# The store that fills the y rows of missing tiles, issued by SyncE in the routing stage in place of ScalarE among the first tiles

## Chip, cores and metric

One core of a Trainium2 chip runs the whole program. The metric is the device time of one execution in microseconds; lower is better. The kernel before was timed in three runs, and one further execution of it was profiled.

## What is computed

The reference is a local attention, followed by a mixture of experts with the two best of eight experts per token, followed by a dense layer with a maximum over three products. All in float32.

```python
def reference(...):
    attn_out = _attn_ref(q, k, v, mem_k, mem_v)          # B=4, H=8, S=768, head 64; chunks of 32 keys
    x = attn_out.transpose(0, 2, 1, 3).reshape(3072, 512)
    x = _moe_ref(x, w_gate, w_noise, noise, w1, w2)
    return _moe2_ref(x, w1, w2, w3, w_out)               # max of three products, then w_out

def _moe_ref(x, w_gate, w_noise, noise, w1, w2):         # 8 experts, 512 -> 1024 -> 512
    noisy_logits = x @ w_gate + log1p(exp(x @ w_noise)) * noise
    top2 = the two largest of noisy_logits per token; top2_w = their softmax
    for e in range(8):
        for k in range(2):
            mask = top2[:, k] == e
            h = np.maximum(x[mask] @ w1[e], 0.0)
            out[mask] += top2_w[mask, k, None] * (h @ w2[e])
```

## The kernel before

The program is written engine by engine: each engine has its own block of instructions, and semaphores order them. It runs through four stages.

**Attention**, 24 blocks of 128 tokens (`U`). Each normalized block `xa` is split into two planes of 16 bits (`planes`, ScalarE) and stored by SyncE to the DRAM tensor `x_rows` (`store_x`). These stores count up the semaphores `x_stored`.

**Routing.** VectorE picks the two best experts per token, ranks the pairs by expert, and TensorE builds the table `tokidx`: for every row of every tile the token that stands there. Each expert gets whole tiles of 128 rows. There are at least 48 tiles in use and room for 55 (`T`). Whether the last seven (`SURE` = 48 up to `T`) are used depends on the data. GpSimd's gathers begin when the table is there (`r_done`) and all x stores have landed.

**Tiles.** For every tile: GpSimd gathers 128 rows of `x_rows` into `xg`; SyncE issues a DMA transpose into `xTp` (`transpose_x`, line 417); VectorE joins the planes (`x_join`, 1032) and after ScalarE's rounding makes the low part `xTL` (1037). TensorE multiplies with the first weights (`up`) in three products, high by high, high by low and low by high. The result `H_ps` is split into planes by ScalarE (`first_planes`, 698) and VectorE (`second_planes`, 1043), transposed by a DMA that SyncE issues (`transpose_h`, 428), joined (`h_join`, 1049), put through the relu by ScalarE and split again (`hTL`, 1054). TensorE multiplies with the second weights (`down`), and ScalarE copies `Y_ps` to `ys` and stores it to the DRAM tensor `y_rows` (`y_out`, 704 and 706). TensorE's order is `up(t + 2)`, `down(t)`. VectorE's order in one step is `second_planes(t + 2)`, `hT_low(t + 1)`, `xT_low(t + 3)`, `x_join(t + 4)`, `h_join(t + 2)`, so `up(t + 3)` stands behind `second_planes(t + 2)`. Beside this the weights of the next expert are loaded in pieces of 512 KB by GpSimd (506), rounded by ScalarE (740) and split by GpSimd (512), in the first steps of each expert.

**Last stage.** Each token's two y rows are gathered from `y_rows` by their slots and weighed; then come the three products, their maximum, and the last product. TensorE has the longest share.

Since a tile above 48 may be missing, its rows of `y_rows` would hold nothing. One large store, DRAM to DRAM, fills rows 6144 to 7039 with bytes of the weights (`filler`, 896 rows of 2 KB, 1792 KB), before any of these tiles is stored. Its semaphore `y_filled` is waited for by ScalarE before the tiles from 48 on (773) and by GpSimd before the first gather of y rows (572). In the kernel before, ScalarE issues the filler at line 764, behind `y_out` of tile 1 and ahead of its loop over the tiles 2 to 47:

```python
filler = weights.rearrange("n p c -> (n p c)")[0:(ROWS - SURE * P) * D].rearrange("(r d) -> r d", d=D)
act.dma_start(y_dram[SURE * P:ROWS, :], filler).then_inc(y_filled, 16)
```

SyncE's order around the routing stage is: the first 22 x stores, two weight loads (`load_first(4)`, `load_first(5)`), the last two x stores (each waits for its planes), then `transpose_x(0, ...)`, which waits for the first gather.

Of the kernel before, what the change touches and what calls it, by code (L numbers as in the profile page):

```python
# [17 lines left out]
P = 128  # L18
# [6 lines left out]
D = H * DH  # L25
# [18 lines left out]
ROWS = T * P  # L44
# [15 lines left out]
SURE = TOPK * U // 2 * 2  # L60


def build(nc, qT, kW, vW, wgn, noise, weights, out):
    x_dram = nc.dram_tensor("x_rows", (N, 2 * D), U16, kind="Internal").ap()
    y_dram = nc.dram_tensor("y_rows", (ROWS, D), F32, kind="Internal").ap()

    with ExitStack() as ctx:
        def sem(name):
            return ctx.enter_context(nc.semaphore(name))
# [28 lines left out]
        def xp(u):  # L98
            return x_front[:, u] if u < 2 * XG else x_last[:, u - 2 * XG]
# [225 lines left out]
        y_filled = sem("y_filled")  # L325
# [23 lines left out]
        def _(sp):  # L349
# [19 lines left out]
            def store_x(u):  # L369
                sp.wait_ge(x_planes, u + 1)  # L370
                sp.dma_start(x_dram[u * P:(u + 1) * P, :], xp(u).rearrange("p two c -> p (two c)")
                             ).then_inc(x_stored[u // XG], 16)
# [31 lines left out]
            load_first(5)  # L404
            for u in range(U - 2, U):
                store_x(u)

            def transpose_x(t, r, j, first=False, third=False):
                if third:
                    sp.wait_ge(x_third_landed, 16)  # L410
                else:
                    sp.wait_ge(xg_landed[j], 16 * (r + 1))
                sp.sem_inc(sp_waited, 1)
                if not first:
                    sp.wait_ge(x_joined, t - 1)
                sp.sem_inc(sp_waited, 1)
                sp.dma_start_transpose(out=xTp[j][:], in_=x_third if third else xg[j][:]
                                       ).then_inc(xT_landed[j], 16)
# [203 lines left out]
        def _(act):  # L622
# [137 lines left out]
                high_due(2 + j)  # L760
                y_out(j, 0, j, True)

            filler = weights.rearrange("n p c -> (n p c)")[0:(ROWS - SURE * P) * D].rearrange("(r d) -> r d", d=D)
            act.dma_start(y_dram[SURE * P:ROWS, :], filler).then_inc(y_filled, 16)
            with act.Fori(0, (SURE - 2) // 2) as i:
                for j in range(2):
                    t = 2 * i + 2 + j
# [747 lines left out]
```

## Time and profile before

| | us |
|---|---|
| three runs: median | 1165.17 |
| lowest and highest | 1164.61, 1170.48 |
| the profiled execution | 1168.71 |
| its span, first to last instruction | 1167.1 |
| TensorE matmul busy | 1112.0 (95%) |
| VectorE, ScalarE, GpSimd busy | 591.8, 382.6, 412.5 |
| DMA: bytes moved | 165.72 MB, 142 GB/s in the mean |

The profile gives every instruction's start and length. Engines are PE (TensorE), PEld (its weight loads, beside the matmuls), DVE (VectorE), ACT (ScalarE), POOL (GpSimd) and SP (SyncE); a q behind a name (SPq, ACTq) is the engine's sequencer, which issues the DMAs. Attention lies in the first 105 us of the span, routing up to 130 us, the tiles up to 750 us, and the last stage behind that. DMAs issued by SyncE run on queue q1, those of ScalarE on q10, those of GpSimd on q0.

### The profile page before, as it was taken

To read this page: it belongs to the slowest core of one execution; us is meant where nothing else is said; L and a number is where in the kernel's file an instruction comes from. 1 tells how busy PE (TensorE), PEld (TensorE's weight loads), DVE (VectorE), ACT (ScalarE), POOL (GpSimd) and SP (SyncE) were. 2 spreads that over 40 slices of the span, in tenths; PEclk is the share of its full clock that TensorE was granted. 3 is DMA by queue.
4 is the path that set the end of the run, shared out by engine and by line. 5 is a ranking of instruction groups with operands and counts; after the bars stand their busy time and mean duration, and the time that the engine had idled before them with its cause. 6 is when DMAs were issued, how large, how long until landed. Compare 5 with 4: busy or idle time off the path is not lost.

```text
span 1167.1 us, 22010 instructions
## 1 busy us (share of the span) xinstructions
PE 1112.0 (95%) x6635; PEld 928.5 (80%) x6636; DVE 591.8 (51%) x708; ACT 382.6 (33%) x533; POOL 412.5 (35%) x396
## 2 busy tenths in 40 slices
PE   7996997799999999999999999599999999999998
PEld 6885876688888888888888888488888888888887
DVE  5887863556674654745547566543522314142120
ACT  4776133334343442533444343211111112111111
POOL 5440164436364372553646456422110202010000
PEclk9998899899999999999999999799999999999999
DMA  9889479758677587675767768422111101110001
GB/s 342 275 282 344 99 160 191 204 135 209 162 199 198 130 205 168 167 202 124 200 180 198 193 161 207 127 73 54 54 55 37 54 37 55 54 37 19 19 10 63
DMA packets 217205, 165.72 MB, mean 142 GB/s; under 512 B 178528, under 2 KB 180192, under 8 KB 217120
## 3 DMA queue, kind: packets, MB, share of 16 engines
q1 hardware_dynamic: 191728, 87.61, 29.4%
q0 software_dynamic: 17744, 61.61, 19.6%
q10 hardware_dynamic: 7680, 15.73, 3.7%
q8 instruction: 40, 0.66, 0.2%
q14 instruction: 13, 0.11, 0.0%
HBM read 95.19 MB, written 28.31 MB: 106 GB/s over the span
## 4 chain that ended last, share of the span: by engine, by line
PE 86%; DMA 6%; issue 2%; DVE 2%; POOL 1%; ACT 1%; SPq 1%; POOLq 0%; DVEq 0%; ACTq 0%
PE A_ps L1307 9%; PE A_ps L1309 8%; PE A_ps L1308 8%; PE H_ps L1307 8%; PE H_ps L1308 7%; PE H_ps L1309 7%; PE Y_ps L1308 7%; PE Y_ps L1307 7%; PE Y_ps L1309 7%; DMA hTp<-hp 4%; PE O_ps L1229 2%; PE S_ps L1204 2%; PE X_ps L1309 1%; PE X_ps L1308 1%; PE C_ps L1309 1%
## 5 line engine op out<-in xcount | busy, mean ns | idle before, releaser
L512 POOL TENSOR_TENSOR wL<-raw,wH 128x1024 f32 (+1 forms) x65 | 167.7, 2580 | 128.0 <-ACT wH L740 118.6
L1307 PE MATMUL H_ps<-wH,xTH 128*128 (+1 forms) x424 | 166.9, 394 | 16.3 <-DVE xTL L1037 16.2
L1307 PE MATMUL A_ps<-x2TH,wH 128*128 128x512 f32 (+1 forms) x456 | 175.5, 385 | 2.9 <-DVE x2TL L1115 2.9
L1049 DVE COPY hc<-hTp 128x2048 uint16<-128x2048 uint16 x55 | 110.8, 2015 | 125.2 <-DMA hTp<-hp 124.9
L1309 PE MATMUL A_ps<-x2TH,wL 128*128 128x512 f32 (+1 forms) x456 | 173.2, 380 | 0.0
L1308 PE MATMUL A_ps<-x2TL,wH 128*128 128x512 f32 (+1 forms) x456 | 173.2, 380 | 0.0
L1307 PE MATMUL Y_ps<-wH,hTH 128*128 x424 | 165.3, 390 | 2.5 <-issue 1.9
L1309 PE MATMUL H_ps<-wH,xTL 128*128 (+1 forms) x424 | 165.5, 390 | 0.0
L1308 PE MATMUL H_ps<-wL,xTH 128*128 (+1 forms) x424 | 165.5, 390 | 0.0
L1309 PE MATMUL Y_ps<-wH,hTL 128*128 x424 | 165.0, 389 | 0.0
L1308 PE MATMUL Y_ps<-wL,hTH 128*128 x424 | 165.0, 389 | 0.0
L1123 DVE TENSOR_TENSOR hm<-hm,A_ps 128x512 f32<-128x512 f32 x36 | 24.7, 687 | 200.4 <-ACT hm L797 200.4
L1043 DVE COPY hp<-H_ps 128x1024 uint16<-128x1024 uint16 x55 | 67.2, 1221 | 102.0 <-PE H_ps L1309 101.7
L1307 PEld LDWEIGHTS H_ps<-wH,xTH 128*128 128x128 f32 x424 | 80.0, 189 | 37.0 <-issue 20.7
L1307 PEld LDWEIGHTS A_ps<-x2TH,wH 128*128 128x128 f32 x456 | 86.6, 190 | 18.9 <-issue 1.9
L698 ACT COPY hp<-H_ps 128x1024 uint16<-128x1024 uint16 x54 | 54.7, 1012 | 137.0 <-PE H_ps L1309 89.9
L1309 PEld LDWEIGHTS A_ps<-x2TH,wL 128*128 128x128 f32 x456 | 86.5, 190 | 16.4
L1308 PEld LDWEIGHTS A_ps<-x2TL,wH 128*128 128x128 f32 x456 | 86.6, 190 | 15.4
L1307 PEld LDWEIGHTS Y_ps<-wH,hTH 128*128 128x128 f32 x424 | 79.6, 188 | 19.6 <-issue 3.2
L1309 PEld LDWEIGHTS H_ps<-wH,xTL 128*128 128x128 f32 x424 | 79.9, 188 | 16.7
L1308 PEld LDWEIGHTS H_ps<-wL,xTH 128*128 128x128 f32 x424 | 80.0, 189 | 16.2
L1309 PEld LDWEIGHTS Y_ps<-wH,hTL 128*128 128x128 f32 x424 | 79.6, 188 | 16.6
(216 smaller groups left out, 1613.9 us busy)
## 6 DMA issues: line engine op xcount, KB each, us to landing
raw<-weights POOLq DMA_DIRECT2D x66, 512.0 KB, 4.6
y_rows<-ys ACTq DMA_DIRECT2D x53, 256.0 KB, 2.5
vS<-vW SPq DMA_DIRECT2D x24, 520.0 KB, 4.5
qs<-qT SPq DMA_DIRECT2D x24, 256.0 KB, 5.5
out<-raw SPq DMA_DIRECT2D x24, 256.0 KB, 2.0
kB<-kW SPq DMA_DIRECT2D x12, 446.0 KB, 5.9
x_rows<-x_front SPq DMA_DIRECT2D x16, 256.0 KB, 8.3
raw<-weights SPq DMA_DIRECT2D x6, 512.0 KB, 5.6
```

Source lines behind the costliest of these rows:

```text
L512: pool.tensor_tensor(wL[:, bass.ds(at, CH)], src, wH[:, bass.ds(at, CH)].bitcast(F32), ALU.subtract).then_inc(w_split, 1)
L698: act.copy(hp3[:, :, 0:F // 2], H_bits[j][:, :, 0:F // 2]).then_inc(h_first, 1)
L1043: dve.tensor_copy(hp3[:, :, F // 2:F], H_bits[j][:, :, F // 2:F]).then_inc(h_second, 1)
L1049: dve.tensor_copy(hc[:].bitcast(U16).rearrange("p k (c two) -> p two k c", two=2), hTp[:].rearrange("p (two k) c -> p two k c", two=2)).th ...
L1123: dve.tensor_tensor(hm[f % 2][:], hm[f % 2][:], a[:, 1], ALU.max).then_inc(max_ab, 1)
L1204: last = mm(S_ps[j][64 * c:64 * c + 64, 2 * hp + g, :], qD[j][:, hp, k], kB[b % 2][:, hp, at:at + KEYS], start=True, stop=True)
L1229: last = mm(O_ps[64 * c:64 * c + 64, head // HP, (head % HP) * VC:(head % HP + 1) * VC], pD[j][:, 4 * hp + 2 * c + h], vS[u % NB][:, hp, c ...
L1307: mm(out_, xH, wH_, start=first, stop=False)
L1308: mm(out_, xH, wL_, start=False, stop=False)
L1309: return mm(out_, xL, wH_, start=False, stop=last)
```

## The change

The filler is issued by SyncE, behind its last x store and ahead of its first transpose. ScalarE issues it no more. The bytes, the rows and the semaphore are the same, and so are both waits for it.

```diff
@@ -404,6 +404,8 @@
             load_first(5)
             for u in range(U - 2, U):
                 store_x(u)
+            filler = weights.rearrange("n p c -> (n p c)")[0:(ROWS - SURE * P) * D].rearrange("(r d) -> r d", d=D)
+            sp.dma_start(y_dram[SURE * P:ROWS, :], filler).then_inc(y_filled, 16)
 
             def transpose_x(t, r, j, first=False, third=False):
                 if third:
@@ -760,8 +762,6 @@
                 high_due(2 + j)
                 y_out(j, 0, j, True)
 
-            filler = weights.rearrange("n p c -> (n p c)")[0:(ROWS - SURE * P) * D].rearrange("(r d) -> r d", d=D)
-            act.dma_start(y_dram[SURE * P:ROWS, :], filler).then_inc(y_filled, 16)
             with act.Fori(0, (SURE - 2) // 2) as i:
                 for j in range(2):
                     t = 2 * i + 2 + j
```

## Rows read from the trace of the kernel before

**Rows 1.** The page, part 1 (busy us by engine) and part 4 (chain by engine).
```profile
PE 1112.0 (95%) x6635; PEld 928.5 (80%) x6636; DVE 591.8 (51%) x708; ACT 382.6 (33%) x533; POOL 412.5 (35%) x396
...
PE 86%; DMA 6%; issue 2%; DVE 2%; POOL 1%; ACT 1%; SPq 1%; POOLq 0%; DVEq 0%; ACTq 0%
```

**Rows 2.** Waits, TensorE, 140 to 235 us: us in total, times, longest us.
```profile
PE H_ps L1307 <- DVE xTL L1037: 16.2, 4, 10.9
```

**Rows 3.** Windows: length, busy PE, PEld, DVE, ACT, POOL, PEclk, DMA share, GB/s.
```profile
116.00:130.00 14.00, 14.00 (x102) 14.00 (x101) 13.03 (x37) 1.26 (x2) 0.00 (x0) 0.74 0.00 1
...
211.30:214.30 3.00, 2.93 (x7) 2.38 (x8) 2.15 (x1) 1.86 (x3) 2.23 (x1) 0.50 1.02 220
214.40:217.40 3.00, 3.00 (x14) 2.45 (x14) 1.87 (x2) 1.51 (x2) 2.23 (x3) 1.00 0.39 122
214.00:700.00 486.00, 485.91 (x2137) 400.43 (x2136) 289.91 (x223) 193.40 (x232) 244.81 (x197) 1.00 0.71 177
```

**Rows 4.** The filler: its issue in the timeline, and its DMA (KB, us to landing).
```profile
180.55 0.65 ACTq L764 DMA_DIRECT2D y_rows<-weights  x1
...
y_rows<-weights ACTq DMA_DIRECT2D x1, 1792.0 KB, 8.7
```

**Rows 5.** DMA, 182 to 185 and 185 to 188.6 us: queue packets, MB, share; issues, landing.
```profile
q10 hardware_dynamic: 160, 1.18, 107.5%
...
xTp<-xg SPq DMA_TRANSPOSE x1, 17.7
...
q10 hardware_dynamic: 27, 0.92, 76.0%
...
xg<-x_rows,ix POOLq DMA_INDIRECT x1, 17.6
hTp<-hp SPq DMA_TRANSPOSE x1, 19.5
```

**Rows 6.** Timeline, SyncE's sequencer, 181 to 200 us: start us, us, instruction.
```profile
181.58 1.23 SPq L417 DMA_TRANSPOSE xTp<-xg  x1
187.41 10.83 SPq L428 DMA_TRANSPOSE hTp<-hp  x1
```

**Rows 7.** Landing, 215 to 700 us, of 44 each: xTp, hTp, xg, in this order.
```profile
DMA to landing us min/median/max: 2.7/2.8/4.7
...
DMA to landing us min/median/max: 3.6/5.1/8.4
...
DMA to landing us min/median/max: 3.3/4.4/7.3
```

**Rows 8.** DMA queues, 189 to 204 us: packets, MB, share of 16 engines.
```profile
q1 hardware_dynamic: 2702, 0.68, 77.2%
q0 software_dynamic: 290, 1.00, 42.1%
```

**Rows 9.** Chain of waits, 184 to 216 us: start us, us, what.
```profile
187.41 19.53 DMA hTp<-hp
...
208.18 1.21 DVE hp L1043
...
210.54 0.69 DVE xTL L1037
```

**Rows 10.** Timeline of VectorE and TensorE around the long wait.
```profile
183.00 3.15 DVE L1049 COPY hc<-hTp 128x2048 uint16<-128x2048 uint16 x1 [4.03 <-DMA hTp<-hp]
...
200.12 0.39 PE L1309 MATMUL Y_ps<-wH,hTL 128*128 x1
211.37 0.79 PE L1307 MATMUL H_ps<-wH,xTH 128*128 x1 [10.87 <-DVE xTL L1037]
```

**Rows 11.** Timeline of SyncE's issues, 104 to 140 us, and chain from 126 us.
```profile
106.06 0.96 SPq L371 DMA_DIRECT2D x_rows<-x_last  x2
133.95 3.43 SPq L417 DMA_TRANSPOSE xTp<-xg  x2
...
130.22 1.26 POOL xg L527
...
131.78 3.57 DMA xg<-x_rows,tokidx
135.50 3.95 DMA xTp<-xg
```

## Prediction

> **What bounds the kernel now.** I read the totals first: TensorE is busy 95% of the span and holds 86% of the chain that ended last, transfers 6% [rows 1]. So a change pays only where it removes a stretch in which TensorE stands still, or loses where it makes one. Next I read the waits of TensorE over the first tiles, from 140 to 235 us: four waits for `xTL`, 16.2 us in all, and one of them is 10.9 us [rows 2]. From 214 to 700 us the matmul row is filled for 485.91 of 486 us at the full clock [rows 3]. What the first tiles lose is therefore not made up later: from 214 us on a tile takes as long as its matmuls, and a loss ahead of that shifts everything behind it.
>
> Where does the one long wait come from? The filler store is issued by ScalarE at 180.55 us and lands 8.7 us later [rows 4]. The transfers by queue show its bytes on q10: 1.18 MB in packets that start in 182 to 185 us, 0.92 MB in 185 to 188.6 us [rows 5] (some 0.26 MB of the first figure is the ordinary y store issued just ahead). SyncE's x transpose, issued at 181.58 us, needs 17.7 us to land; the h transpose issued at 187.41 needs 19.5 us and the gather issued in the same stretch 17.6 us [rows 5, 6]. From 215 to 700 us, over 44 of each, the longest are 4.7, 8.4 and 7.3 us, with medians of 2.8, 5.1 and 4.4 us [rows 7]. From 189 to 204 us the transpose queue q1 moves only 0.68 MB in 15 us while its packets fill 77% of the engines' time [rows 8]. So there is one slow stretch of transfers in the trace; it starts under the filler and outlasts it by some 16 us. The chain of waits runs through it: the h transpose, 19.53 us, then VectorE's steps to `xTL` at 210.54 us [rows 9], and TensorE, whose last matmul began at 200.12 us and took 0.39 us, goes on at 211.37 us [rows 10].
>
> **The change part by part.** *Removed from among the tiles: the filler.* On ScalarE the issue is 0.65 us at 180.55 us; the next ScalarE instruction waited for a transfer anyway, so that part is worth nothing. What counts are its packets. Without them I let the h transpose issued at 187.41 us land like the 44 later ones, after 5.1 us in the median, at most 8.4 us. From its landing (206.94 us: 187.41 + 19.53) to the matmul at 211.37 us passed 4.43 us: join, second half planes, `hTL`, `xTL` on VectorE. With 5.1 us TensorE's operand is there at 187.41 + 5.1 + 4.43 = 196.9 us, with 8.4 us at 200.2 us. TensorE finishes the work ahead at 200.12 + 0.39 = 200.5 us. So the wait is gone in both cases, by a margin of 3.6 or 0.3 us. The gain is 211.37 − 200.51 = 10.86 us. The x transpose ahead of it starts behind an h transpose whose join VectorE begins at 183.00 us [rows 10]; even with 4.7 us it is there by 188 us.
>
> *The clock.* While TensorE idled, its granted clock fell to half (1.2 of 2.4 GHz). From 211.3 to 214.3 us 7 matmuls were issued at 0.50, in an equal stretch behind it 14 at 1.00 [rows 3]. Half of 3.0 us, 1.5 us, was lost there and comes back too if the wait goes.
>
> *What is late next.* With the transfer back at 5.1 us the next tile's matmuls are wanted some 10.9 us later, at 211.4 us. Its h transpose can be issued 2.5 us after the first landed (208.18 + 1.21 − 206.94 us by the chain), at 195.0 us, and needs 8.4 + 4.43 us at worst: 207.9 us, in time. The other three waits in [rows 2], 16.2 − 10.9 = 5.3 us together, lie ahead of the filler and stay. I leave 0 to 3 us for a short wait that appears where the long one was: weight loads still run beside these transposes.
>
> *Added: one issue on SyncE at 107.0 us.* The last two x stores are issued from 106.06 to 107.02 us, and SyncE's next issue is at 133.95 us, where it waits for a gather [rows 11]. 0.65 us in a hole of 26.9 us costs nothing; nothing of SyncE is queued ahead of its time, since the filler waits for nothing. Its transfer stands behind the x stores in SyncE's own queue, so `x_stored` isn't held up by it. From 116 to 130 us the transfer share is 0.00 and 1 GB/s moves [rows 3]: the hole is 14 us. The filler needs between 5.6 us (its packets' time, 183 to 188.6 us [rows 5]) and 8.7 us (issue to landing [rows 4]); begun at 116 us it ends at 121.6 to 124.7 us. The first gather is issued at 130.22 us and the one on the chain at 131.78 us [rows 11]. So the cost is nothing, with 5.5 us to spare; if the cover were gone, all of 5.6 to 8.7 us would lie ahead of tile 0. The unknown is whether the slow stretch belongs to the filler's wake and comes along: bounds 0 and 14 us (a gather at 17.6 in place of 3.57 us), and I take 0, because the engines stand empty for 5.5 us or more in between. The later waits for `y_filled`, on ScalarE and GpSimd, are far behind either place: nothing.
>
> The Trainium skill (DMA: Bandwidth & Descriptors, Issuing engines are not separate DMA queues) says that transfers of all issuing engines run on the same 16 engines and interleave. By that rule the move from ScalarE's to SyncE's queue is worth nothing by itself, and all of the effect comes from the time of issue; the trace agrees as far as it goes, since a filler on q10 held up transposes on q1 [rows 5].
>
> *Sum.* Profiled execution: 1168.71 − 10.86 − 1.5 = 1156.4 us. That execution was 3.5 us above the median of the three runs (1165.17). If those 3.5 us lie in this very wait, the change brings every run to 1156.4; if they lie elsewhere, the median becomes 1165.17 − 12.4 = 1152.8. I take a point between: **1155.0 us**, own range 1151.5 to 1159.
>
> **The rivals.**
>
> *A, the wake is not the filler's.* The filler's own packets are gone by 188.6 us, and what follows until 205 us is a collision of two transposes, two weight loads and a gather, which would come anyway. Then only the filler's packets are saved: the x transpose starts at 183 instead of 188.6 us, and the wait shrinks by up to 5.6 us. Result 1165.2 − 5.6 = 1159.6 us, up to 1163 if only part is saved. For it: the slow packets are seen after the filler's last. Against it: such collisions recur with each expert's weights, and in 486 us none took an h transpose over 8.4 us. The Trainium skill (same page, Queues, rings and completion order) says an engine takes turns between queues packet by packet; by that rule nothing but the filler's own time could be charged to it, which is this case A. The trace speaks against so short a reach, but doesn't exclude it.
>
> *B, the wait only shrinks for want of slack.* The transposes land normally, but the chain h transpose, join, planes, `xTL` is nearly as long as a tile's matmuls, and waits of 3 to 6 us are spread over the next tiles. Result 1165.2 − 12.4 + 3 to 6 = 1156 to 1159 us.
>
> *C, nothing.* Something else made that one execution slow there (the three runs spread over 5.9 us), and the median has no such wait: 1165 us.
>
> *D, slower: the wake travels.* The filler leaves the engines slow, not for a time but until they have served other work. Then the gather at 131.78 us takes 17.6 instead of 3.57 us, and the first x transpose on the chain 17.7 instead of 3.95 us [rows 5, 11]. If only the gather is hit, +14.0 − 12.4 gives +1.6 us; with both, +27.8 − 12.4 = +15.4 us, 1180 us. It decides for slower by over 0.5% once more than 18.2 us are lost ahead of tile 0. Against it: the idle stretch ahead of the gather.
>
> **How the numbers follow.** Forecast 0.68, A 0.12, B 0.10, C 0.06, D 0.04. 0.5% is 5.8 us, about what a measurement of this kernel can tell from no change, so faster means below 1159.3 us. That holds for the forecast, for B and for a small part of A: 0.79. Within 0.5%: most of A, C and the mild half of D, 0.18. Slower: 0.03. The range takes in the forecast's and B's: 1151.5 to 1160.5 us.
>
> **What would show it.** In the changed kernel's trace: 1.8 MB on q1 in large packets between about 116 and 122 us, no transfer in flight at 130 us, and the gather near 3.6 us (else D). Between 180 and 215 us no h transpose over 8.4 us (else A), TensorE's longest wait for `xTL` under 3 us (else B), and the clock at 1.00 throughout. The stretch from 214 us to the end should keep its length and move forward by 10 to 13 us. The forecast is wrong if an equally long wait stands at tile 6, or a new one ahead of tile 0.

## The result, and the profile after

| | before | changed |
|---|---|---|
| median of 20 runs each, us | 1167.62 | 1159.81 |
| lowest and highest | 1161.97, 1174.16 | 1155.53, 1167.26 |
| the profiled execution | 1168.71 | 1159.86 |
| its span | 1167.1 | 1158.3 |

The ratio of the changed kernel to the one before is 0.9943, with a 95% interval of 0.9927 to 0.9959: 5.7 per thousand faster, or 6.7 us. The sum in the prediction gave 12.4 us, and its forecast of 1155.0 us lay 10.2 us below the median then known (1165.17). Two later comparisons of the same pair gave 0.9958 (0.9930 to 0.9986) and 0.9938 (0.9914 to 0.9962).

The first profile of the changed kernel agrees with the prediction step by step up to tile 51. First the added part: SyncE's issue, the filler's landing, the gather and the transpose on the chain (timeline, DMA issues, chain of waits; start us, us, what). They answer to [rows 4] and [rows 11].

```profile
108.25 0.62 SPq L408 DMA_DIRECT2D y_rows<-weights  x1
134.34 3.32 SPq L419 DMA_TRANSPOSE xTp<-xg  x2
```

```profile
y_rows<-weights SPq DMA_DIRECT2D x1, 1792.0 KB, 13.2
```

```profile
130.66 3.52 DMA xg<-x_rows,tokidx
134.34 4.46 DMA xTp<-xg
```

The filler lands 13.2 us after its issue, at 121.5 us: the packets of SyncE's queue fill the engines' time without a gap from 106 to 118 us. They are of 2 to 3 KB each until 114 us, and 2.1 MB, mostly in large ones, start from 114 to 120 us. So the filler's come behind those issued before it. The gather is issued 9 us after the landing and takes 3.52 us (3.57 before). Then the stretches of time, in the columns of [rows 3]:

```profile
124.00:130.00 6.00, 6.00 (x45) 6.00 (x43) 4.83 (x12) 0.00 (x0) 0.00 (x0) 0.74 0.01 3
...
189.00:204.00 15.00, 15.00 (x68) 12.43 (x67) 6.92 (x6) 7.12 (x9) 9.60 (x8) 1.00 0.93 214
205.00:700.00 495.00, 494.91 (x2178) 407.86 (x2177) 293.62 (x228) 197.48 (x237) 250.15 (x200) 1.00 0.71 178
```

The queues are empty ahead of the gather (3 GB/s), and TensorE works all through 189 to 204 us. Its waits from 140 to 235 us, against 16.2 us in [rows 2], and the landing of h transposes issued from 160 to 230 us:

```profile
PE H_ps L1307 <- DVE xTL L1037: 3.6, 2, 2.2
PE Y_ps L1307 <- DVE hTL L1054: 1.8, 1, 1.8
```

```profile
DMA to landing us min/median/max: 3.7/6.0/7.5
```

The wait of 10.9 us at tile 6 is gone, and no h transpose there takes over 7.5 us. So where did 12.4 − 8.8 us of the profiled pair go? I take one mark for all that follows: VectorE's `second_planes` of tile 51, behind which the last tiles begin. From its like of tile 8 to that of tile 51 every profile of this study has 469.5 to 469.7 us, so the mark moves only by what happens ahead of tile 8. Of the kernel before and of the changed one:

```profile
709.88 1.22 DVE L1043 COPY hp<-H_ps 128x1024 uint16<-128x1024 uint16 x1 [2.04 <-PE H_ps L1309]
...
698.79 1.22 DVE L1043 COPY hp<-H_ps 128x1024 uint16<-128x1024 uint16 x1 [1.56 <-PE H_ps L1309]
```

It is 11.1 us earlier. Behind the mark 2.3 us are lost again up to the first matmul of the last stage (757.15 − 709.88 = 47.3 us before, 748.36 − 698.79 = 49.6 us after). There the h transposes stand in the chain of waits; before and after:

```profile
711.34 5.12 DMA hTp<-hp
...
723.69 6.41 DMA hTp<-hp
...
732.74 5.17 DMA hTp<-hp
...
741.17 8.33 DMA hTp<-hp
```

```profile
700.24 8.54 DMA hTp<-hp
...
714.27 8.65 DMA hTp<-hp
...
725.52 4.86 DMA hTp<-hp
...
733.01 7.70 DMA hTp<-hp
```

25.0 us against 29.8 us, part of it hidden. Whether this belongs to the change, one pair of profiles can't say; five of each kernel (below) show no such difference.

### The profile page after: what moved, and what is told of

Its sections match the earlier page's. It is cut to its first block, busy times and chain, and to the rows that moved or that the text cites. A ratio compares the mean times of both kernels' runs of the same rounds, so it can differ in the third digit from the quotient of the medians.

```text
span 1158.3 us, 22010 instructions
## 1 busy us (share of the span) xinstructions
PE 1114.6 (96%) x6635; PEld 931.1 (80%) x6636; DVE 586.6 (51%) x708; ACT 383.0 (33%) x533; POOL 411.5 (36%) x396
## 4 chain that ended last, share of the span: by engine, by line
PE 90%; DMA 5%; DVE 2%; issue 1%; ACT 1%; SPq 1%; POOL 0%; DVEq 0%; POOLq 0%; ACTq 0%
PE A_ps L1307 9%; PE A_ps L1309 9%; PE A_ps L1308 9%; PE H_ps L1307 8%; PE H_ps L1309 8%; PE H_ps L1308 8%; PE Y_ps L1307 8%; PE Y_ps L1308 8%; PE Y_ps L1309 8%; DMA hTp<-hp 3%; PE O_ps L1229 2%; PE S_ps L1204 2%; PE X_ps L1309 1%; PE X_ps L1308 1%; PE C_ps L1309 1%; PE C_ps L1308 1%
## 5 line engine op out<-in xcount | busy, mean ns | idle before, releaser
L1309 PEld LDWEIGHTS A_ps<-x2TH,wL 128*128 128x128 f32 x456 | 86.5, 190 | 16.4
L1308 PEld LDWEIGHTS Y_ps<-wL,hTH 128*128 128x128 f32 x424 | 80.2, 189 | 16.7
```

What stands on the lines that cost most here:

```text
L1308: mm(out_, xH, wL_, start=False, stop=False)
L1309: return mm(out_, xL, wH_, start=False, stop=last)
```

## The experiments

The theories in the texts on record: **W**, the wait at tile 6 has nearly the same length in every execution, and part of the gain is given back later; **V**, the wait is drawn anew in each execution; **A**, it is a collision of transposes, weight loads and a gather that can come without the filler too.

**Both kernels unchanged, four further profiles of each.** No edit.

> The kernel before, unchanged, profiled a second time. Two theories of why the change gave some 7 us in the median and not 12. Theory W (the gain is given back later): the wait of TensorE at tile 6 is as long in every execution, 10 to 12 us with the half clock behind it, and the h and x transposes issued at about 181 and 187 us again need over 15 us. Theory V (the wait varies): this execution shows another length of it, between 2 and 8 us, and transposes of 8 to 14 us there. Both: time against the kernel before 1.000.

> The kernel before, unchanged, profiled a third time. So far its wait at tile 6 was 10.9 and 5.8 us. Theory V (the wait is drawn anew in each execution): a third value, between 3 and 11 us, with the longest h transpose of that stretch between 10 and 20 us. Theory W (its length is nearly fixed, 5.8 was the exception): 10 to 11 us.

> The kernel before, a fourth profile. Both theories: a wait at tile 6 is there. The lengths so far are 10.9, 5.8 and 5.9 us; expected 5 to 11 us, and the second planes of tile 51 at 705 to 711 us.

> The kernel before, a fifth profile. So far the second planes of tile 51 came at 709.9, 706.4, 706.4 and 707.5 us. Expected 705 to 710 us, with an h transpose of more than 12 us issued between 185 and 191 us.

> The changed kernel, unchanged, profiled a second time. Theory W: no wait over 2.5 us at tile 6, VectorE's second planes of tile 51 at about 699 us, but again some 2 to 5 us lost in the last tiles (transposes of 8 us and half clock from about 724 us). Theory V: no wait at tile 6, and the last tiles differ from the first profile by a few us either way. Time about 0.994 of before.

> The changed kernel again, a third profile. Theory A+V (the slow stretch at tile 6 is a collision of two transposes, two weight loads and a gather; the filler makes it certain, without it it comes in some executions): either no wait at tile 6 and VectorE's second planes of tile 51 at 698 to 699 us, or a wait of 3 to 6 us and 702 to 706 us. Theory W (only the filler can make it): 698 to 699 us. Time 0.994 to 0.996 of before.

> The changed kernel, a fourth profile, with the same two outcomes as the third: by theory A+V about one look in four shows a wait of 3 us or more at tile 6, by theory W none does.

> The changed kernel, a fifth profile. So far the second planes of tile 51 came at 698.8, 698.3, 705.8 and 702.6 us. Expected 698 to 706 us, and, where it is over 700, an h transpose of more than 10 us issued between 185 and 210 us.

The first matmul behind the wait in the four further profiles of the kernel before (timeline of TensorE, in brackets the wait), to be set beside 10.87 us in [rows 10]:

```profile
206.91 0.79 PE L1307 MATMUL H_ps<-wH,xTH 128*128 x1 [5.78 <-DVE xTL L1037]
```

```profile
207.10 0.79 PE L1307 MATMUL H_ps<-wH,xTH 128*128 x1 [5.91 <-DVE xTL L1037]
```

```profile
207.62 0.79 PE L1307 MATMUL H_ps<-wH,xTH 128*128 x1 [6.66 <-DVE xTL L1037]
```

```profile
210.16 0.79 PE L1307 MATMUL H_ps<-wH,xTH 128*128 x1 [7.65 <-DVE xTL L1037]
```

So the wait is there in all five profiles, but 10.9 us was the longest; the others are 5.8 to 7.7 us. Behind each the matmul takes 0.79 us, and the granted clock is 0.50. In the changed kernel the third and fourth profile have a wait too, one tile later. For each of the two stand below the first matmul behind the wait (timeline), the load in the chain of waits, and the h transpose (DMA issues, us to landing); the third profile's rows first:

```profile
218.08 0.79 PE L1307 MATMUL H_ps<-wH,xTH 128*128 x1 [4.57 <-DVE xTL L1037]
```

```profile
199.75 11.53 DMA raw<-weights
```

```profile
hTp<-hp SPq DMA_TRANSPOSE x1, 12.8
```

```profile
214.66 0.49 PE L1307 MATMUL H_ps<-wH,xTH 128*128 x1 [3.23 <-DVE xTL L1037]
```

```profile
197.92 9.92 DMA raw<-weights
```

```profile
hTp<-hp SPq DMA_TRANSPOSE x1, 11.4
```

A weight load of 512 KB took 11.5 and 9.9 us, where the median from 215 to 700 us is 4.5 us (kernel before), and the h transpose issued beside it, at 198.7 and 196.6 us, 12.8 and 11.4 us. No filler is in flight there, so such a slow stretch needs none.

The load does harm by a second way too. ScalarE copies each loaded piece (`wH`) in the same order of instructions as the relu (`hTH`), and it waited for the piece until the transpose had landed. So the relu came late, behind ScalarE's other copies, and VectorE's `hTL` waited for it. In the third profile (timelines of ScalarE and VectorE):

```profile
211.46 1.06 ACT L742 CAST wH<-raw 128x1024 f32 x1 [8.29 <-DMA raw<-weights]
```

```profile
216.11 1.22 DVE L1054 SCALAR_TENSOR_TENSOR hTL<-hc,hTH 128x1024 fp32r<-128x1024 f32 x1 [2.15 <-ACT hTH L726]
```

From the landing at 211.50 us to the matmul at 218.08 us pass 6.6 us instead of the 4.43 us behind the wait in the first profile of before. In the fourth profile VectorE waits 2.16 us at the same place. So about 2.2 us of the waits of 4.57 and 3.23 us come through ScalarE.

The marks, and the time from the mark to the first matmul of the last stage, in us:

| profile | before: mark | to last stage | changed: mark | to last stage |
|---|---|---|---|---|
| 1 | 709.88 | 47.3 | 698.79 | 49.6 |
| 2 | 706.36 | 48.7 | 698.32 | 47.4 |
| 3 | 706.36 | 44.9 | 705.83 | 48.6 |
| 4 | 707.48 | 48.2 | 702.56 | 46.3 |
| 5 | 710.00 | 50.0 | 696.41 | 47.4 |
| mean | 708.0 | 47.8 | 700.4 | 47.9 |

The marks are 7.6 us apart in the mean, the stretch behind them is the same. W falls: nothing is given back at the end, and the 2.3 us of the first pair lie within the spread of the profiles. V holds, and 7.6 us agrees with the 6.7 us of the ratio. The expectation for the changed kernel was a wait at tile 6 in about one profile in four. None had one at tile 6; two in five had one at tile 7. Two smaller expectations missed: the h transpose of the second profile of before took 15.6 us (8 to 14 by V), and the fifth mark of the changed kernel, 696.41, lay below 698.

**Only the tile at which ScalarE issues the filler: behind tile 19, and behind tile 21.** The loop over the tiles is cut in two, with the store in between.

```diff
-            act.dma_start(y_dram[SURE * P:ROWS, :], filler).then_inc(y_filled, 16)
-            with act.Fori(0, (SURE - 2) // 2) as i:
...
+            middle(0, 9)
+            act.dma_start(y_dram[SURE * P:ROWS, :], filler).then_inc(y_filled, 16)
+            middle(9, (SURE - 2) // 2)
```

`middle` holds the loop's old body; for tile 21 the cut is at 10.

> The filler on ScalarE as before but behind y_out of tile 19 instead of tile 1 (the loop over the tiles is cut in two). If the collision at tile 6 would come anyway (rival A): transposes at 181 and 187 us over 12 us again, wait at tile 6 of 5 us or more. If the filler makes it: no such wait at tile 6, and at about 375 us transposes of 12 us or more; TensorE waits there 5 to 11 us if there is no more slack than at tile 6, under 3 us if a tile without weight loads has slack. Time 0.990 to 1.000 of before.

> The filler on ScalarE behind y_out of tile 21, two tiles later than in the run at tile 20, at about 399 us, where weight pieces are loaded and an x transpose is under way. Theory of the collision (the slow stretch needs the filler together with weight loads, gathers and transposes): h or x transposes of 10 us or more right behind 399 us and a wait of TensorE of 2 to 11 us there; time 0.995 to 1.000. Theory of the first tiles (only there is there too little lead, and the kind of traffic does not matter): transposes under 9 us and no wait, time 0.995.

Behind tile 19: ratio 0.9955 (0.9929 to 0.9980), mark 698.25. The wait at tile 6 is 0.4 us. The filler runs at 377 us while no weight load and no gather is under way, and its neighbours are as quick as ever; transposes of 12 us or more were expected beside it (DMA from 377 to 386 us, us to landing):

```profile
y_rows<-weights ACTq DMA_DIRECT2D x1, 1792.0 KB, 7.7
y_rows<-ys ACTq DMA_DIRECT2D x1, 256.0 KB, 2.0
hTp<-hp SPq DMA_TRANSPOSE x1, 4.1
xTp<-xg SPq DMA_TRANSPOSE x1, 2.7
```

Behind tile 21, at 404.7 us, it does run among weight loads, and lands after 9.0 us; the next h transpose (issued at 410.34) takes until 417.70 us, 7.4 us. TensorE waits nowhere from 220 to 700 us: the expectation of transposes of 10 us and a wait of 2 us or more was wrong. So filler and weight loads together don't always make a slow stretch; what the later tiles have that the first ones lack, no run here separates. But this kernel has a slow stretch at tile 6, where it has no filler at all (chain of waits, and timeline of TensorE):

```profile
187.49 13.05 DMA hTp<-hp
```

```profile
205.00 0.49 PE L1311 MATMUL H_ps<-wH,xTH 128*128 x1 [2.97 <-DVE xTL L1041]
```

Its mark is 703.75, the ratio 0.9951 (0.9924 to 0.9977). That is rival A's mechanism: the same transpose as in [rows 9] takes 13.05 us instead of 19.53, without the filler's bytes.

**Only the pieces in which the filler moves, and only its size.** The source becomes the first half of each 4 KB row, so each row of 2 KB is a piece of its own:

```diff
-            filler = weights.rearrange("n p c -> (n p c)")[0:(ROWS - SURE * P) * D].rearrange("(r d) -> r d", d=D)
+            filler = weights.rearrange("n p c -> (n p) c")[0:ROWS - SURE * P, 0:D]
```

> The kernel before with the filler at its old place, but its source is the first half of each 4 KB row, so that it moves in 896 pieces of 2 KB and not in 32 of 56 KB; same bytes. If the large pieces make the slow stretch: transposes at 181 and 187 us land within 9 us, the wait at tile 6 is under 4 us, time 0.992 to 0.996 of before. If it is the bytes from DRAM to DRAM, whatever their pieces: a wait of 8 to 12 us as before, time 1.000.

Ratio 1.0024 (0.9995 to 1.0052), filler landed after 16.5 us, wait at tile 6 of 9.8 us, mark 708.21. In this one profile smaller pieces don't take the wait away. Next, half of the rows at the old place and the other half behind tile 19:

```diff
+            act.dma_start(y_dram[SURE * P:SURE * P + half, :], filler).then_inc(y_filled, 16)
+            middle(0, 9)
+            act.dma_start(y_dram[SURE * P + half:ROWS, :], filler).then_inc(y_filled, 16)
+            middle(9, (SURE - 2) // 2)
```

> At the old place behind tile 1 only half of the rows are filled (0.92 MB), the other half behind tile 19. If the delay goes with the bytes in flight: filler landing in 4 to 5 us, the longest transpose there 8 to 11 us, wait at tile 6 of 0 to 4 us, time 0.995 to 0.998. If it is a state that any such store brings about: a wait of 5 to 11 us as before, time 1.000.

Ratio 0.9961 (0.9938 to 0.9984), mark 701.38; no h transpose from 160 to 230 us takes over 8.7 us, and no wait is left at tile 6. The half filler lands after 7.8 us, not the 4 to 5 us expected. A wait of 3.8 us stands two tiles earlier, at 177 us (2.2 us in the first profile of before). It can't be the half filler's, whose issue is later:

```profile
180.81 0.49 PE L1313 MATMUL H_ps<-wH,xTH 128*128 x1 [3.77 <-DVE xTL L1043]
```

```profile
182.90 0.65 ACTq L775 DMA_DIRECT2D y_rows<-weights  x1
```

So half of the bytes left no wait behind them; one profile can't give the slope.

**Only the weight loads: GpSimd brings an eighth of each piece.** Before, with the filler at its old place, and the changed kernel. The weights are then others, so the products are not the reference's.

```diff
-                pool.dma_start(raw[j][:], weights[bass.ds(n, 1)].rearrange("o p c -> (o p) c")
+                pool.dma_start(raw[j][:, 0:CH // 8],
+                               weights[bass.ds(n, 1)].rearrange("o p c -> (o p) c")[:, 0:CH // 8]
```

> The kernel before with the filler at its old place, but GpSimd's weight loads (line 506) bring only an eighth of each piece; the rest of the buffer keeps old bytes, so the products are those of other weights. If the filler alone makes the slow stretch: transposes of 12 us or more at 181 to 187 us and a wait of 5 us or more. If it takes the collision with the weight loads: transposes under 10 us and a wait under 3 us at tile 6; second planes of tile 51 at 698 to 701 us; time 0.990 to 0.996 of before.

> The kernel before with its filler at the old place and the same light loads, a second profile. If filler and transposes alone seldom collide: no h transpose over 10 us at 181 to 190 us, no wait over 3 us at tile 6. If the first profile of it was luck: a wait of 5 us or more.

> The changed kernel with GpSimd's weight loads (line 508 there) cut to an eighth of each piece, the rest of the buffer keeping old bytes, so the products are those of other weights. If the waits of 3 to 5 us seen at tile 7 in two of four profiles of the changed kernel come from the weight loads beside the transposes: no h transpose over 9 us, no wait over 2.5 us behind 170 us, second planes of tile 51 at 697 to 699 us, time 0.990 to 0.993 of before, and no more than 2 us below the run with the filler at its old place and the same light loads. If they have another source: a wait of 3 to 5 us as often as before.

Waits of TensorE from 140 to 235 us, filler at the old place, first and second profile, and the changed kernel:

```profile
PE H_ps L1308 <- DVE xTL L1038: 4.8, 3, 2.1
```

```profile
PE H_ps L1308 <- DVE xTL L1038: 6.4, 4, 2.2
```

```profile
PE H_ps L1308 <- DVE xTL L1038: 4.7, 3, 2.1
```

The marks are 698.67, 699.92 and 699.38 us, the ratios 0.9924 (0.9887 to 0.9960) for the first and 0.9921 (0.9902 to 0.9940) for the third. With light loads it makes no difference where the filler is issued, and no h transpose from 180 to 215 us takes over 7.3 us in the three profiles. The third mark is a little above the 697 to 699 us expected. An x transpose beside the filler still takes 8.2 and 8.1 us (2.8 us at that place in the changed kernel with light loads), but no wait over 2.2 us comes of it. So the filler with transposes alone is harmless to TensorE, and the long waits need the full weight loads. (These ratios hold more than this term: the stretch behind the mark is 43 to 45 us here instead of 48, since the last loads are light too.)

**The change without its cover.** SyncE issues the filler only when the table is ready, together with the first gathers.

```diff
+            sp.wait_ge(r_done, 1)
             sp.dma_start(y_dram[SURE * P:ROWS, :], filler).then_inc(y_filled, 16)
```

> The changed kernel with one wait more: SyncE issues the filler only when the table is ready (r_done, 130 us), so that it is in flight together with the first gathers and transposes; the idle stretch of the queues no longer covers it. The price of lost cover by the prediction: 5.6 to 8.7 us ahead of tile 0, up to 14 us if the first gather is drawn out as at tile 6. Time against before 0.998 to 1.006; first matmul of tile 0 at 146 to 155 us instead of 140.7.

Chain of waits around tile 0, and TensorE's waits from 130 to 235 us:

```profile
130.86 8.58 DMA xg<-x_rows,tokidx
...
139.60 2.83 DMA xTp<-xg
```

```profile
PE H_ps L1308 <- DVE xTL L1038: 7.4, 2, 5.1
```

Ratio 0.9996 (0.9975 to 1.0017): the whole gain is gone. The gather takes 8.58 us instead of 3.52; the mark is 704.59, which is 6.8 us behind the three marks of the changed kernel without a wait at tile 7 (697.8 in the mean). The first matmul came at 144.7 us, a little below the 146 us expected. In the changed kernel's first profile it came at 141.09 us, so 3.6 us are lost at tile 0 (the gather takes 5.1 us more, the transpose behind it 1.6 us less) and the rest of the 6.8 us behind it. So it is the idle stretch from 121.5 to 130 us that makes the place in the routing stage free.

## Why the prediction was right in its mechanism and wrong in its size

- **What bounds the kernel** was read rightly: 469.5 to 469.7 us from tile 8 to tile 51 in every profile, so a wait ahead of it moves all behind it, one for one.
- **The added part** cost nothing, as said: idle queues ahead of the gather, 3.52 us for it. The price without cover (5.6 to 8.7 us) came out at 6.8 us by the mark of one profile.
- **The term that was mis-sized is "the gain is 211.37 − 200.51 = 10.86 us".** Two steps failed in it. First, it took the wait of one execution. In five profiles it was 10.9, 5.8, 5.9, 6.7 and 7.7 us, a mean of 7.4 us, and the prediction had the longest. Second, it let every h transpose among the first tiles land "like the 44 later ones", after at most 8.4 us, once the filler is gone. That bound came from the steady stretch. Among the first tiles of kernels with no filler there, an h transpose took 11.4, 12.8 and 13.05 us in three profiles, and waits of 3.0 to 4.6 us came back. In the changed kernel this happened at tile 7. The prediction had put its transpose at 195.0 us and its matmuls at 207.9 us at worst, "in time"; it was issued at 198.7 and 196.6 us, took 12.8 and 11.4 us, and the way behind it took 6.6 us and not 4.43, as ScalarE waited for a weight load. The waits, 4.57 and 3.23 us in two profiles of five, are 1.6 us in the mean of the five. That is inside the 0 to 3 us that the prediction left for a short wait, but its sum took nothing for it.
- **The clock**: the direction held, the size did not. TensorE worked at a granted clock of 0.50 for 3.0 us behind the longest wait, and for 4.7 to 5.8 us behind the other four. For example, the wait of 5.78 us ends at 206.91 us (second profile; columns of [rows 3]), and the clock rises at about 211.5 us. Half of TensorE's busy time at the half clock is lost: 1.5, 2.4, 2.3, 2.8 and 2.8 us in the five profiles of before, 2.35 us in the mean, and 1.5 and 1.7 us in the two of the changed kernel that wait, 0.64 us in the mean of five.

```profile
207.00:211.20 4.20, 4.20 (x10) 3.34 (x11) 0.93 (x2) 1.76 (x3) 2.88 (x2) 0.50 1.10 263
```

- **The sum redone** with these means: (7.37 + 2.35) − (1.56 + 0.64) = 7.5 us, against 7.6 us by the marks. The prediction had 10.86 + 1.5 = 12.4 us. It did consider that the 3.5 us by which the profiled execution was slow might lie in this very wait, and 10.9 − 7.4 = 3.5 us is what the five profiles give; but its point took in only a part of that.
- **The range.** The measured median, 1159.81 us, lies above the forecast's own range (1151.5 to 1159) and just inside the one that took in B's (to 1160.5). That it lies there is no merit of B, whose mechanism was not found.
- **Rival A** was given 0.12 and a price of 5.6 us. Its mechanism, the collision of transposes, weight loads and a gather that comes without the filler, is shown as far as transposes and weight loads go: by the slow stretch of the kernel that fills behind tile 21, by the changed kernel's waits at tile 7, and by the light loads, which take the long waits away with the filler in place. What A had wrong is that the collision would come anyway: with the filler it came in five profiles of five, in the changed kernel in two of five. The forecast and A were no alternatives; both hold in part. The argument against A, that 486 us of later tiles show no such transpose, was true of those tiles and did not carry over to the first ones.
- **B** (waits spread for want of slack) forecast waits of the size that profiles 3 and 4 of the changed kernel show, but not their cause: the transposes did not land normally. **C** fell with the wait in all five profiles of before. **D** fell with the gather of 3.52 us.
- **How far the filler reaches.** The h transpose issued at 186 to 191 us took 12.7 to 19.5 us in the five profiles of before, 16.4 us in the mean, and 7.3 us in the first of the changed kernel. That difference of 9.1 us, and the marks' 7.6 us with the changed kernel's own collisions counted in, are more than the 5.6 us of the filler's own packets. A likely link is that the filler holds up loads and transposes, which then meet and slow each other; that is argued from the order of the events, not shown. The Trainium skill (DMA: Bandwidth & Descriptors, Queues, rings and completion order) has each engine take turns between the queues packet by packet; by that rule, as the prediction used it, the reach ends with the filler's last packet, and the runs speak against such a use of it.

**Open**: why one execution of the same program has the slow stretch and the next does not, why more than the filler's 5.6 us are lost by it, and why TensorE waits for no transfer from 228 to 700 us in any profile, though weight loads run there too. No run took the gather out, so its part in the collision is argued from the order of the events, and the weight loads were lightened, not moved.

## What to carry to other kernels

A wait read from one profile is one draw. Where transfers collide, take its length from several profiles before it goes into a sum: here one profile said 10.9 us and five said 7.4 us. To bound what a transfer will take once a neighbour is gone, use rows from the same stretch and the same neighbours, not the steady state. And a bulk store that nobody waits for is best put where the queues stand empty; check that the hole is longer than the store: issued at 130.6 us instead of 108.25 us, together with the gathers, the same store took the whole gain back.

## What the runs showed that was not expected

- A store of 1.8 MB cost nothing at 377 us (landed in 7.7 us, transposes 4.1 and 2.7 us beside it), no wait at 405 us among weight loads (landed in 9.0 us), and there were 5.8 to 10.9 us of waiting with it at 181 to 184 us. Bytes and pieces are the same.
- Splitting it into pieces of 2 KB nearly doubled its landing (16.5 us instead of 8.7) and did not take the wait behind it away (9.8 us).
- Weight loads with an eighth of the bytes brought both kernels to the same mark (698.7 to 699.9 us), wherever the filler stood.
